# The first feed-forward block of a mixer kernel is built from an early read and from rows still in SBUF

**Profile.** How to read it: one execution, slowest core, us unless ns; L and a number is a source line. 1 busy time by engine, 2 the same in 40 slices (tenths; PEclk the granted TensorE clock), 3 DMA queues, 4 the chain that set the end, 5 groups by cost and what they waited for, 6 DMA issues and landing times.

```text
span 448.0 us, 8542 instructions
## 1 busy us (share of the span) xinstructions
PE 423.7 (95%) x3105; PEld 383.4 (86%) x3105; DVE 252.4 (56%) x416; ACT 202.1 (45%) x339; POOL 78.4 (17%) x105
## 2 busy tenths in 40 slices
PE   7998968999999999999999947999999999999997
PEld 6988858989898989898989836988898899889985
DVE  7578973739292929384756556954546055444400
ACT  1556532562635444453626236862446144543300
POOL 5724504014141414141404020000000000000000
PEclk9999998999999999999999987999999999999999
DMA  8999962809484756656494117000100100000001
GB/s 309 405 409 409 403 259 68 307 27 313 157 296 174 253 217 235 235 196 263 155 392 159 35 61 267 1 1 24 47 2 0 47 23 0 23 23 23 0 25 47
DMA packets 27423, 70.47 MB, mean 157 GB/s; under 512 B 3136, under 2 KB 3136, under 8 KB 27392
## 3 DMA queue, kind: packets, MB, share of 16 engines
q1 hardware_dynamic: 23280, 59.25, 35.4%
q0 software_dynamic: 2816, 9.18, 5.5%
q10 hardware_dynamic: 1296, 1.60, 1.0%
HBM read 59.27 MB, written 10.75 MB: 156 GB/s over the span
## 4 chain that ended last, share of the span: by engine, by line
PE 84%; DMA 10%; DVE 2%; issue 1%; SPq 1%; ACT 0%; POOL 0%; POOLq 0%; DVEq 0%; ACTq 0%
PE bank L1093 26%; PE bank L1095 26%; PE bank L1094 26%; DMA qk_sb<-in_qk_dram 8%; PE bank L1103 2%; PE bank L984 1%; PE bank L1011 1%; DMA keep<-y_dram 1%; PE bank L1022 1%; DMA x_tok<-x_dram,slots 1%; DMA y_dram<-y_sb,y_slots 1%; PE bank L1170 0%; SPq L353 0%; PE bank L998 0%; DVE slot_row L793 0%
## 5 line engine op out<-in xcount | busy, mean ns | idle before, releaser
L837 DVE TENSOR_TENSOR wl<-raw,wh 128x1024 fp32r<-128x1024 f32 x64 | 73.4, 1220 | 1.8 <-ACT wh L521 1.8
L1093 PE MATMUL bank<-xh,wh 128*128 128x256 f32 x256 | 72.5, 283 | 0.8 <-DVE xl L852 0.8
L1095 PE MATMUL bank<-xh,wl 128*128 128x256 f32 x256 | 72.5, 283 | 0.0
L1094 PE MATMUL bank<-xl,wh 128*128 128x256 f32 x256 | 72.4, 283 | 0.0
L521 ACT ACTIVATE wh<-raw 128x1024 fp32r<-128x1024 f32 x64 | 61.7, 1055 | 2.4 <-issue 1.3
L1093 PE MATMUL bank<-wh,hh 128*128 128x512 f32 x128 | 50.6, 396 | 0.0
L1093 PEld LDWEIGHTS bank<-xh,wh 128*128 128x128 f32 x256 | 49.1, 192 | 1.3 <-DVE xl L852 1.0
L1094 PE MATMUL bank<-wl,hh 128*128 128x512 f32 x128 | 49.9, 390 | 0.0
L1095 PE MATMUL bank<-wh,hl 128*128 128x512 f32 x128 | 49.9, 390 | 0.0
L1094 PEld LDWEIGHTS bank<-xl,wh 128*128 128x128 f32 x256 | 49.1, 192 | 0.3
L1095 PEld LDWEIGHTS bank<-xh,wl 128*128 128x128 f32 x256 | 49.1, 192 | 0.0
(11 more groups left out here) (174 smaller groups left out, 789.6 us busy)
## 6 DMA issues: line engine op xcount, KB each, us to landing
raw<-in_w_dram SPq DMA_DIRECT2D x64, 512.0 KB, 7.0
qk_sb<-in_qk_dram SPq DMA_DIRECT2D x12, 512.0 KB, 12.7
kv_sb<-in_kv_dram SPq DMA_DIRECT2D x12, 512.0 KB, 11.0
keep<-y_dram SPq DMA_DIRECT2D x12, 256.0 KB, 4.6
out_dram<-o_sb SPq DMA_DIRECT2D x12, 256.0 KB, 2.0
raw<-in_w_k_dram SPq DMA_DIRECT2D x4, 512.0 KB, 10.1
raw<-in_w_v_dram SPq DMA_DIRECT2D x4, 512.0 KB, 7.9
x_dram<-keep ACTq DMA_DIRECT2D x6, 256.0 KB, 6.8
```

What stands on the lines that cost most here:

```text
L837: dve.tensor_tensor(parts[1 - p][1][:, c, :], raw[:, c, :], parts[1 - p][0][:, c, :].bitcast(F32), ALU.subtract).then_inc(s["part_l"], 1)
L1093: pe.matmul(ps, lhsT=a_high, rhs=b_high, start=start, stop=False)
L1094: pe.matmul(ps, lhsT=a_high, rhs=b_low, start=False, stop=False)
L1095: return pe.matmul(ps, lhsT=a_low, rhs=b_high, start=False, stop=stop)
```

**Timings so far.**

| what | before |
| --- | --- |
| time, median of 3 runs (lowest to highest) | 450.29 us (449.79 to 450.64) |
| the profiled execution's own time | 449.88 us |
| its span in the profile | 448.0 us |
| TensorE matmul busy | 423.7 us, 95% of the span |
| TensorE weight load busy | 383.4 us, 86% |
| VectorE, ScalarE, GpSimd busy | 252.4, 202.1 and 78.4 us |
| the chain that ended last | TensorE 84%, DMA 10%, VectorE 2% |

**Task.**

```python
def _moe_ref(x, w_gate, w_local, w1, w2):      # x (2, 768, 512), w1 (8, 512, 1024), w2 (8, 1024, 512)
    ...
            h = np.maximum(x[b, s] @ w1[e], 0.0)      # e: this token's expert
            out[b, s] = p[e] * (h @ w2[e])            # p: softmax of the gate's logits
    ...

def _moe2_ref(x, mu_k, mu_r, w_k, w_v, w_r):
    x_prev = np.concatenate([np.zeros((B, 1, D)), x[:, :-1, :]], axis=1)
    xk = mu_k * x + (1.0 - mu_k) * x_prev
    xr = mu_r * x + (1.0 - mu_r) * x_prev
    k = np.maximum(xk @ w_k, 0.0)
    v = k * k @ w_v
    r = 1.0 / (1.0 + np.exp(-(xr @ w_r)))
    return r * v
```

**Change tried.** Four things are changed together.

- The first three tiles of `y_dram` are read into `early` as soon as the w1 products of the last unit are over and the scatters of all units but the last have landed. Those rows of `y_dram` are zeroed beforehand, so tokens of the last unit read as zero. GpSimd weights the three tiles, TensorE transposes them into four PSUM banks (`z_bank`, one for each 128 columns of the model dimension).
- The last unit's rows are added to these banks by matmuls. Their moving operand is a 0/1 table, `into`, which has a one where a slot's token equals the column's. The rows are weighted by `num_slot`, the probability gathered by slot from a new DRAM tensor, `num_dram`, and split into high and low parts.
- The first block is mixed directly from the PSUM banks. Low parts of the last two weight chunks and of half of w_r stand at new places in VectorE's order, the other half of w_r goes to GpSimd.
- The feed-forward's loop is written out. Nine tiles (three for each later block) are weighted and copied by ScalarE alone and transposed by TensorE between the first and second 128 tokens of the block before; VectorE's loop over the experts is written out too. Buffers are laid out anew for this.

```diff
+        num_dram = nc.dram_tensor("num_dram", [N + P, 1], F32).ap()
...
-        wrh, wrl, kkh, kkl, xkh, xkl, xrh, xrl = lay(
+        wrh, wrl, xkh, xkl, xrh, xrl, kkh, kkl = lay(
             PART1, RAW, ("wrh", [P, KD, D], F32R), ("wrl", [P, KD, D], F32R),
-            ("kkh", [P, KF, HB], F32R), ("kkl", [P, KF, HB], F32R), ("xkh", [P, KD, HB], F32R), ("xkl", [P, KD, HB], F32R),
-            ("xrh", [P, KD, HB], F32R), ("xrl", [P, KD, HB], F32R))
+            ("xkh", [P, KD, HB], F32R), ("xkl", [P, KD, HB], F32R), ("xrh", [P, KD, HB], F32R), ("xrl", [P, KD, HB], F32R),
+            ("kkh", [P, KF, HB], F32R), ("kkl", [P, KF, HB], F32R))
+
+        LOW1 = PART1 + HL // 2
+        early, yh0, yl0, yw0, into = lay(LOW1, LOW1 + 4 * KD * F, ("early", [P, 3, D]), ("yh0", [P, D], F32R), ("yl0", [P, D], F32R),
+                                         ("yw0", [P, D]), ("into", [P, 2, HB + 2], F32R))
         (yT,) = lay(RAW, KEEP, ("yT", [P, KD, BLOCKS * (HB + 1)]))
-        c_bufs = lay(TEMP, REST, *[(f"kk{i}", [P, HB]) for i in range(KK)], *[(f"mix{i}", [P, HB]) for i in range(KD)])
-        kk, mix = c_bufs[0:KK], c_bufs[KK:]
-        ro_bufs = lay(KEEP, TEMP, *[(f"r_sb{i}", [P, D]) for i in range(3)], *[(f"o_sb{i}", [P, D]) for i in range(3)])
-        r_sb, o_sb = ro_bufs[0:3], ro_bufs[3:6]
+        c_bufs = lay(TEMP, TEMP + 16384, *[(f"kk{i}", [P, HB]) for i in range(KK)], *[(f"mix{i}", [P, HB]) for i in range(KD)],
+                     ("yh1", [P, D], F32R), ("yl1", [P, D], F32R))
+        kk, mix = c_bufs[0:KK], c_bufs[KK:KK + KD]
+        yh, yl = (yh0, c_bufs[KK + KD]), (yl0, c_bufs[KK + KD + 1])
+        r_sb = lay(KEEP, TEMP, *[(f"r_sb{i}", [P, D]) for i in range(3)])
+        o_sb = lay(RAW + 4 * KD * BLOCKS * (HB + 1), KEEP, *[(f"o_sb{i}", [P, D]) for i in range(3)])
         WR_TILE = 8
         (wr_raw,) = lay(TEMP - 4 * KD * D, TEMP, ("wr_raw", [P, 2, 2 * D]))
...
+        z_bank = (psX, psL, psO, psU)
...
+            sp.dma_start(y_dram[0:HB, :].rearrange("(n p) d -> p n d", p=P),
+                         zrows[:, :].unsqueeze(1).to_broadcast([P, 3, D])).then_inc(s["y_zeroed"], 16)
+            sp.dma_start(num_dram[N:N + P, :], zrows[:, 0:1]).then_inc(s["y_zeroed"], 16)
+            sp.wait_ge(s["num_done"], 1)
+            sp.dma_start(num_dram[0:N, :].rearrange("(n p) o -> p (n o)", p=P), num[:, :], allow_slow_non_contiguous=True).then_inc(s["num_stored"], 16)
...
             total = all_units(sp)
+
...
+            sp.wait_ge(s["h_ps"], total * 4)
+            sp.sem_inc(s["sp_passed"], 1)
+            for n in range(3):
+                sp.dma_start(early[:, n, :], y_dram[n * P:(n + 1) * P, :]).then_inc(y_in[n], 16)
+
             for a in range(2):
                 sp.wait_ge(y_out[a], total * 16 + 16)
+                sp.sem_inc(s["sp_passed"], 1)
             sp.wait_ge(s["x_ps_done"], total * 2 + 2)
-            for n in range(NT):
+            sp.sem_inc(s["sp_passed"], 1)
+            for n in range(3, NT):
                 if n == WR_TILE:
-                    sp.wait_ge(s["wrl_done"], 2)
+                    for c in range(2):
+                        sp.wait_ge(wr_low_done(c), 1)
                 sp.dma_start(keep[:, n, :], y_dram[n * P:(n + 1) * P, :]).then_inc(y_in[n], 16)
...
-            with pool.Fori(0, total) as u:
-                pool.wait_ge(s["x_ps_done"], u * 2 + 2)
-                pool.tensor_copy(x_slots[:, :], slots[:, bass.ds(u * 2 + 2, 2)]).then_inc(s["x_slots_done"], 1)
-                pool.wait_ge(s["x_slots_done"], u + 1)
+
+            def fetch_next(begun):
+
+                pool.wait_ge(s["x_ps_done"], begun * 2)
+                pool.tensor_copy(x_slots[:, :], slots[:, bass.ds(begun * 2, 2)]).then_inc(s["x_slots_done"], 1)
+                pool.wait_ge(s["x_slots_done"], begun)
...
                 pool.sem_inc(s["pool_passed"], 1)
                 fetch(x_slots)
+
+            def send(begun, a):
+
+                pool.wait_ge(y_out[a], begun * 16)
+                pool.sem_inc(s["pool_passed"], 1)
+                pool.tensor_copy(y_slots[:, a:a + 1], slots[:, bass.ds(begun * 2 + a - 2, 1)]).then_inc(s["y_slots_done"], 1)
+                pool.wait_ge(s["y_slots_done"], begun * 2 + a)
+                pool.wait_ge(s["y_done"], begun * 2 + a)
+                pool.wait_ge(y_out[1 - a], begun * 16 + a * 16)
+                pool.sem_inc(s["pool_passed"], 1)
...
                 for a in range(2):
-                    pool.wait_ge(y_out[a], u * 16 + 16)
-                    pool.sem_inc(s["pool_passed"], 1)
-                    pool.tensor_copy(y_slots[:, a:a + 1], slots[:, bass.ds(u * 2 + a, 1)]).then_inc(s["y_slots_done"], 1)
-                    pool.wait_ge(s["y_slots_done"], u * 2 + a + 1)
-                    pool.wait_ge(s["y_done"], u * 2 + FIRST + a + 1)
-                    pool.wait_ge(y_out[1 - a], u * 16 + a * 16 + 16)
-                    pool.sem_inc(s["pool_passed"], 1)
-                    pool.indirect_dma_start(out=y_dram[:, :], out_offset=bass.IndirectOffsetOnAxis(ap=y_slots[:, a:a + 1], axis=0),
-                                            in_=y_sb[a], in_offset=None).then_inc(y_out[a], 16)
+                    send(u + 1, a)
+
+            fetch_next(total)
+            pool.tensor_copy(last_slots[:, :], slots[:, bass.ds(total * 2 - 2, 2)]).then_inc(s["last_done"], 1)
+            pool.tensor_copy(last_tok[:, :], slots[:, bass.ds(total * 2 - 2, 2)]).then_inc(s["last_done"], 1)
+            pool.wait_ge(s["last_done"], 2)
+            pool.wait_ge(s["num_stored"], 16)
+            for a in range(2):
+                pool.indirect_dma_start(out=num_slot[:, a:a + 1], out_offset=None, in_=num_dram[:, :],
+                                        in_offset=bass.IndirectOffsetOnAxis(ap=last_slots[:, a:a + 1], axis=0)).then_inc(s["num_in"], 16)
+            pool.wait_ge(s["h_ps"], total * 4)
+            pool.sem_inc(s["pool_passed"], 1)
+            index = yw0[:, 0:HB + 2]
+            pool.iota(index, pattern=[[1, HB + 2]], base=-1, channel_multiplier=0,
+                      allow_small_or_imprecise_dtypes=True).then_inc(s["index_done"], 1)
+            pool.wait_ge(s["index_done"], 1)
+            for a in range(2):
+                pool.tensor_scalar(into[:, a, :], index, last_tok[:, a:a + 1], None, ALU.is_equal).then_inc(s["into_done"], 1)
+            for n in range(3):
+                pool.wait_ge(y_in[n], 16)
+                pool.tensor_scalar(early[:, n, :], early[:, n, :], num[:, n:n + 1], None, ALU.mult).then_inc(s["early_done"], 1)
+            send(total, 0)
+            pool.wait_ge(s["yh_done"], 1)
+            pool.tensor_tensor(out=yl[0], in0=yw0, in1=yh[0].bitcast(F32), op=ALU.subtract).then_inc(s["yl0_done"], 1)
+            send(total, 1)
+            pool.wait_ge(s["wrh_done"], 1)
+            pool.tensor_tensor(out=wr_parts[1][:, 0, :], in0=wr_raw[:, 0, :], in1=wr_parts[0][:, 0, :].bitcast(F32),
+                               op=ALU.subtract).then_inc(s["wrl0_done"], 1)
...
+            act.wait_ge(s["num_in"], 32)
+            act.wait_ge(s["y_done"], total * 2)
+            act.sem_inc(s["act_passed"], 1)
+            act.wait_ge(s["into_done"], 2)
+            act.activation(yw0, y_sb[0], ACT.Copy, scale=num_slot[:, 0:1]).then_inc(s["yw0_done"], 1)
+            act.wait_ge(s["yw0_done"], 1)
+            act.activation(yh[0], yw0, ACT.Copy).then_inc(s["yh_done"], 1)
             act.wait_ge(s["wr_in"], 16)
-            act.wait_ge(s["y_ps"], total * 2 + FIRST)
             for c in range(2):
                 act.activation(wr_parts[0][:, c, :], wr_raw[:, c, :], ACT.Copy).then_inc(s["wrh_done"], 1)
+
+            act.wait_ge(s["y_done"], total * 2 + 1)
+            act.sem_inc(s["act_passed"], 1)
+            act.activation(yh[1], psU[:, :], ACT.Copy, scale=num_slot[:, 1:2]).then_inc(s["yh_done"], 1)
...
+            def mix_high(blk, m, count):
 
                 dst = (xkh, xrh)[m]
                 for c in range(KD + 1):
                     if c < KD:
-                        if not first:
-
+                        if count == 0:
+                            act.wait_ge(s["z_ps"], c + 1)
+                        else:
                             act.wait_ge(s["mixl_done"], count * KD + c + 1 - KD)
-                            act.sem_inc(s["act_passed"], 1)
-                        act.activation(mix[c], yT[:, c, bass.ds(blk * (HB + 1), HB)], ACT.Copy,
-                                       scale=omu_sb[:, m, c:c + 1]).then_inc(s["prev_done"], 1)
+                        before = z_bank[c][:, 0:HB] if blk == 0 else yT[:, c, blk * (HB + 1):blk * (HB + 1) + HB]
+                        act.activation(mix[c], before, ACT.Copy, scale=omu_sb[:, m, c:c + 1]).then_inc(s["prev_done"], 1)
                     if c >= 1:
                         act.wait_ge(s["mixed_done"], count * KD + c)
                         act.activation(dst[:, c - 1, :], mix[c - 1], ACT.Copy).then_inc(s["mixh_done"], 1)
...
```

(253 more changed lines are left out.)

16 lines of the change are left out of this document (removed).

**After the run.** Run time went up by 1.2%.

The changed kernel took 456.10 us (median of 4 runs, 454.81 to 456.86) against 450.47 us (449.79 to 450.80) for the kernel before. The ratio is 1.012, with a 95% interval of 1.0098 to 1.0142: 5.6 us slower, where 445.4 us had been forecast. The span of the profiled execution went from 448.0 to 454.1 us.

What follows compares the result with a forecast made beforehand. TensorE was taken as the bottleneck nearly everywhere, with gain only in its gap before the first w_k product: 9.5 saved - 1.8 transposes - 3.0 wait = 4.7 us net, giving 445.4 us, range 442.8 to 448.4.

Steps and rivals of the forecast that it cites:

- one of two ways to be slower: Stores of num ahead of weight loads hold TensorE over 6 us; other way: GpSimd's serial chain slowed; about 452 us, slower 0.09.
- the turn: Last expert product to first w_k product: scatter and read back leave the path, 14.8 us becomes 5.3, saving 9.5 us.
- the assumed 1.1 us each: GpSimd's early tables or weightings, five at about 1.1 us, fit into the 11 us after the last w1 products.
- The forecast's parts: In the gap: copy 0.70 us, high and low part about 0.65 each, two matmuls 0.5, first quarter's mixing 2.66.
- the net gain of 4.7: Whole kernel: 9.5 us saved, less 1.8 for transposes and 3.0 for TensorE's added wait.
- the transposes: The gap's 28 shrink to 12; 36 instead of 20 follow on TensorE's full stretch, 16 more costing 1.8 us.
- the wait for the squared ReLUs: First block: r mixing between two batches of four squared ReLUs makes TensorE wait some 3 us more.
- 5.5 and 0.8 of edges: First block: r mixing 5.5 us and edges 0.8, with the ReLU batches 15.1 us from the first finished product on.

**Why the prediction was wrong.**

- **Main cause.** The first two gathers of x by slot, which open the experts' work, share the DMA engines with the new stores of the probability table `num`, made of single 4-byte words that adjoin in DRAM: 1536 of them, and 128 zero words behind the table. The gathers landed after 12.9 us instead of 3.5, and the first expert product began at 85.64 us instead of 75.35. With the 1536 words stored after the first unit's transposes and the 128 words written as one run of 512 bytes, and nothing else altered, the changed kernel took 443.68 us instead of 456.10. The kernel before with only the store of the 1536 words added took 461.20 us instead of 450.27. The change's design gains 6.6 us; these two stores cost 12.4.
- **The failed step.** The prediction put the new stores at nothing in its sum. It named them as one of two ways to be slower ("the store of single words of num ahead of the weight loads holds TensorE for over 6 us more", about 452 us), with a chance of 9% for all ways together. It thought of the weight loads behind the store in its queue. Those had time: from 90.10 to 274.50 us TensorE was busy throughout. What had none were the gathers on GpSimd's queue, issued at 68.60 and 70.00 us around the store's 69.25, on whose landing TensorE was waiting. No row of before was read for that stretch, though the kernel before already shows TensorE waiting for these very gathers (0.6 us).
- **A second loss behind the first.** TensorE stood idle from 74.0 to 81.4 us; within that wait its granted clock fell from 1.00 (74 to 76 us) to 0.50 (from 77 us on; from 2.4 to 1.2 GHz), and it came back at about 90.1 us. The gathered tiles were transposed at half clock, so from the first of these transposes to the first expert product it took 4.23 us instead of 3.07. Its first 4.46 us of expert products ran at half clock, and the experts took 188.86 us instead of 186.90. With the stores out of the way they took 186.91 us at clock 1.00. So of 12.25 us, 9.13 are the later first transpose (81.41 instead of 72.28 us), 1.16 the slower way from there to the first product, and 1.96 the slower products; the last two, 3.1 us, go with the half clock.
- **Right: the turn.** From the last expert product to the first w_k product the forecast was 5.3 us instead of 14.8, 9.5 us saved. Measured: 5.80 us, 9.0 us saved. The gap was in small steps (0.70, 0.70 and 0.76 us for the copy, the high and the low part, with 0.1 us between them). GpSimd's 4.66 us for three early tiles, over the assumed 1.1 us each, did not matter, since it ended 3.2 us before it was needed. (The forecast's parts add up to 5.2 us, and 450.3 less the net gain of 4.7 is 445.6 rather than 445.4 us; neither slip matters here.)
- **Right in kind: the transposes.** 36 transposes stand between later products, 12 in 1.31 us, 3.9 us together; the stretch from the first w_v product to the end grew by 4.24 us. Before, 20 of them stood earlier, in the first block.
- **Mis-sized: the wait for the squared ReLUs.** The forecast had TensorE wait some 3 us before the first w_v product, since the mixing for w_r now stands between two batches. It waited 1.0 us. The two batches took 4.8 and 4.7 us, as the 4.8 forecast for each, but the mixing overlaps them at its seams and added 4.0 us between them instead of 5.5 and 0.8 of edges: from the first finished product at 287.34 us to the last low part at 300.8 us it was 13.5 us and not 15.9. This term, 2.0 us too large, is most of why the design without the two stores gives 443.7 us where 445.4 had been forecast. The turn gave 0.5 us less than forecast, and in that run the experts began 0.36 us earlier than in the kernel before, for which no run shows a cause.
- **The zeroing was innocent.** The 768 KB of zeros written to `y_dram` just ahead of the gathers were in every variant of the changed kernel, also in the one that began its experts at 74.99 us.

**What to carry to other kernels.**

A small store is not cheap because it has few bytes: look at the number of separate pieces and at how crowded their targets are, and at every transfer in flight beside it on any queue, first of all those that an engine waits for at once. When a change needs a new table in DRAM, write it by contiguous runs, or issue it where the transfers beside it have a whole stage to land. Cut two traces at the same few events before explaining a difference; here the stretch that the change was made for went as planned, and the loss stood in one that its purpose does not touch.

**What the runs showed of the hardware.**

- 1536 words of 4 bytes (6 KB), adjoining in DRAM, took 12.3 us to land in the kernel before; with their targets 512 bytes apart 4.3 us; as 128 runs of 48 bytes 1.6 us. The 128 adjoining words (512 bytes) took 9.3 us, part of it behind 768 KB of zeros on the same queue. So neither the bytes nor the number of pieces alone sets the time; where the words lie does most. The Trainium skill, on the page "DMA: Bandwidth & Descriptors", section "Specifications", says that transfers below 512 bytes make the DMA do a read-modify-write. That fits the dear adjoining words, if the writes into one stretch wait for each other, but the runs of 48 bytes are below 512 bytes too and cost the kernel no time that can be measured (450.34 against 450.43 us; the gathers landed after 4.1 instead of 3.5 us); by that rule alone they would be slow, and the measurement decides. That writes of different DMA engines collide in a stretch is our reading of the three layouts; no row shows the collision itself.
- The store held gathers on another queue: 12.9 us instead of 3.5, a gather packet taking 0.86 us on average instead of 0.19. The Trainium skill says on the same page, in "Queues, rings and completion order", that the increment of a semaphore lands only after every earlier write of that DMA engine, across its queues. The trace agrees as far as it goes: in the kernel before with the words added, gathers and store landed after 12.4 and 12.3 us, nearly the same time. But that order alone does not explain the delay: in that run only 69 of the gathers' 160 packets had moved by 76 us, all 160 in the kernel before. And with the 128 words alone in flight the words landed at about 74.8 us, but TensorE's wait for the first gather ended only at 77.8 us; there too 69 of the 160 packets had moved by 76 us. So the gathers' own packets were late.
- The granted clock was down at 0.50 for the first 4.46 us of products after a wait of 7.4 us, at 0.50 from 76 to 82 us after waits of 2.2 and 1.0 us (the words 512 bytes apart), and at 0.65 on average over the 14.81 us of the turn before. In the changed kernel's turn, where TensorE's longest wait was 0.9 us, it stayed at 1.00.
